# Expert ranks and one-hot matrices of the first five chunks in the sixth chunk; the second slot's first layer inside the first slot's second

### Which function is being tuned?

```python
# q, k, v: 4 x 8 x 576 x 64, window of 64 keys
x = attn(q, k, v)                      # 2304 x 512
x = ((x @ w1) * (x @ w2)) @ w3 @ w_out # 512 -> 1024 -> 1024 -> 512
logits = x @ w_gate                    # 2304 x 8
e_idx = argmax(logits, axis=1)
gate_w = softmax(logits)[token, e_idx]
eom = sigmoid(x @ w_output_gate)[token, e_idx]
for e in range(8):
    mask = e_idx == e
    h = maximum(x[mask] @ ew1[e], 0)   # 512 -> 1024
    out[mask] = gate_w[mask] * eom[mask] * (h @ ew2[e])
```

### What does the change do?

The early chain takes in five chunks (ECH = 5) and runs in the sixth, for all experts: expert choice, ranks within each expert and the matrices R of 15 tiles, which stay for the later sorting. Behind the sixth chunk only its three tiles are left to choose and rank. The base of each expert is then added to the place of the slot, not to the row in it. The low part of slot 0's rows, the second half of slot 0's ReLU (now on ScalarE), the scales' products (two halves between `h_transposes`), slot 1's first layer (between the steps f = 5 and f = 6 of slot 0's second layer) and the split of slot 1's rows (behind the tables) change their places. The buffers move to parts of xTh and xTl that earlier chunks have left, and the expert weights' first loads wait for the end of the attention.

```diff
@@ sizes and loads
-    ECH = NSUP * NCH - 2
+    ECH = NSUP * NCH - 1
...
-            sp.wait_ge(early_ok, 1)
+            sp.wait_ge(o_done, UNITS * NGRP)
@@ TensorE
                 for f in range(KF):
                     around(attend, attend_end, b, f, parity, lambda: hidden_tile(f))
-                    if cc == ECH and f == 1:
+                    if final and f == 1:
                         early_ranks()
-                    if cc == ECH and f == 4:
+                    if final and f == 4:
                         early_ids()
-                if final:
-                    x_transposes(0, bank[7])
                 for n, tt, i in row_tiles:
                     around(attend, attend_end, b, KF + i, parity, lambda: row_tile(i, n, tt))
+                    if final and i == 1:
+                        x_transposes(0, bank[7])
                     if final and i == CT:
-                        rank()
...
+                        last_ranks()
+
+
+            def ranks(cols, done):
+                n = cols.stop - cols.start
+                pe.matmul(bank[4][:, 0:n], upper[:, :], oh[:, cols], start=True, stop=True)
+                pe.matmul(bank[5][:, 0:n], ones[:, :], oh[:, cols], start=True, stop=True).then_inc(done, 1)
 
             def early_ranks():
                 pe.wait_ge(const_ok, 2)
                 pe.wait_ge(early, EARLY_OH)
-                pe.matmul(bank[4][:, 0:ET], upper[:, :], oh0[:, :], start=True, stop=True)
-                pe.matmul(bank[5][:, 0:ET], ones[:, :], oh0[:, :], start=True, stop=True).then_inc(early_rank, 1)
+                ranks(slice(0, EE), early_rank)
+
+            def last_ranks():
+                pe.wait_ge(rt, RT_OH)
+                ranks(slice(EE, TE), rt_pe)
 
             def early_ids():
-                pe.wait_ge(early, EARLY_R + ET)
+                pe.wait_ge(early, EARLY_TOK)
                 for t in range(ET):
-                    mm = pe.matmul(bank[6][:, 0:2], R0[t][:, :], tok0[:, 2 * t:2 * t + 2], start=(t == 0), stop=(t == ET - 1))
+                    pe.wait_ge(early_R, t + 1)
+                    mm = pe.matmul(bank[6][:, 0:2], R[t][:, :], tok0[:, 2 * t:2 * t + 2], start=(t == 0), stop=(t == ET - 1))
                 mm.then_inc(early_id, 1)
...
-            def routed(dst, values):
-                for t in range(NT):
-                    pe.wait_ge(rt_R, t + 1)
+            def routed(dst, values, tiles):
+                for t in tiles:
                     mm = pe.matmul(dst[:, 0:2 * NSLOT], R[t][:, :], values[:, t * 2 * NSLOT:(t + 1) * 2 * NSLOT],
                                    start=(t == 0), stop=(t == NT - 1))
-                mm.then_inc(rt_Ru, 1)
+                return mm
...
             def slot_ids():
                 pe.wait_ge(rt, RT_IDS)
-                routed(bank[6], ids)
-
-            def slot_scales():
+                pe.wait_ge(rt_R, NT - ET)
+                routed(bank[6], ids, range(NT)).then_inc(rt_Ru, 1)
+
+            def slot_scales(half):
                 pe.wait_ge(rt, RT_SCALES)
-                routed(bank[7], scales)
+                mm = routed(bank[7], scales, range(half * (NT // 2), (half + 1) * (NT // 2)))
+                if half:
+                    mm.then_inc(rt_Ru, 1)
...
                         mm = product3(bank[1 + n][:, :], xsTh[:, ks], xsTl[:, ks], wh, wl, kt == 0, kt == KD - 1)
-                        if between and (n, kt) == (1, 0):
-                            between()
                     mm.then_inc(h_done, 1)
-
-            def h_transposes(s):
+                    if between and n == 0:
+                        between()
...
                     mm.then_inc(th_done, 1)
+                    if between:
+                        between(n)
...
-                    if between and f == KF // 2 - 1:
-                        between()
+                    if between:
+                        between(f)
...
-            def second_rows():
-                x_transposes(1)
-                slot_scales()
+            def second_slot(f):
+                if f == KF // 2 - 1:
+                    x_transposes(1)
+                if f == KF - 3:
+                    hidden(1, 0)
+                    x_transposes(2)
 
             for_chunks(chunk)
 
             pe.wait_ge(xB_ok, NT + 1)
             hidden(0, 0, slot_ids)
             pe.wait_ge(xA_ok, NT + 1)
-            h_transposes(0)
-            project(0, 0, 0, second_rows)
-            hidden(1, 0)
-            x_transposes(2)
+            h_transposes(0, slot_scales)
+            project(0, 0, 0, second_slot)
             pe.wait_ge(tab_ok, 1)
             for_slots(pe, body)
@@ ScalarE
                 if final:
-                    xs_out(0, bank[7])
                     for part in range(2):
                         for p in range(NP1):
                             split_hi(0, part, p)
+                            if (part, p) == (1, 1):
+                                xs_out(0, bank[7])
...
@@ -849,12 +866,14 @@
             relu(0)
             for c in range(NP1 // 2, NP1):
                 split_hi(1, 0, c)
+            act.wait_ge(h_done, 2)
+            act.activation(h_sb[:, 512:FF], bank[2][:, :], ACT.Relu).then_inc(h_okD, 1)
             hT_out(0)
             xs_out(1)
+            relu(1)
+            xs_out(2)
             act.wait_ge(scale_ok, 1)
             y_scaled(0)
-            relu(1)
-            xs_out(2)
             act.wait_ge(tab_ok, 1)
             for c in range(NP1):
                 split_hi(1, 1, c)
@@ VectorE
                 for f in range(KF):
                     around(attend, attend_end, b, f, parity, lambda: hidden_tile(f))
-                    if cc == ECH and f == 0:
-                        early_members()
-                    if cc == ECH and f == 2:
+                    if final and f == 0:
+                        early_experts()
+                    if final and f == 2:
                         early_places()
-                    if cc == ECH and f == 6:
+                    if final and f == 5:
                         early_rows()
-                if final:
-                    xs_out(0, bank[7])
                 for n, tt, i in row_tiles:
                     if final and n == 1:
-                        for p in (2 * tt, 2 * tt + 1):
-                            split_lo(0, p // NP1, p % NP1)
+                        split_lo(0, 2 * tt // NP1, 2 * tt % NP1)
+                        if tt < CT - 1:
+                            split_lo(0, (2 * tt + 1) // NP1, (2 * tt + 1) % NP1)
+                        else:
+                            xs_out(0, bank[7])
                     around(attend, attend_end, b, KF + i, parity, lambda: row_tile(i, n, tt))
...
+            def experts(then, t0, t1):
+                n, ts = t1 - t0, slice(t0 * E, t1 * E)
+                then(dve.tensor_reduce(mx[:, t0:t1], lv[:, t0:t1, 0:E], AX.X, ALU.max))
+                then(dve.tensor_tensor(te(dl)[:, t0:t1, :], lv[:, t0:t1, 0:E], over(mx[:, t0:t1], E), ALU.subtract))
+                then(dve.tensor_scalar(cand[:, ts], dl[:, ts], 0.0, None, ALU.is_ge))
+                then(dve.tensor_tensor(te(cand)[:, t0:t1, :], te(cand)[:, t0:t1, :], under(eio, n), ALU.mult))
+                then(dve.tensor_reduce(rb[:, t0:t1], te(cand)[:, t0:t1, :], AX.X, ALU.max))
+                then(dve.tensor_tensor(te(oh)[:, t0:t1, :], te(cand)[:, t0:t1, :], over(rb[:, t0:t1], E), ALU.is_equal))
+
+            def ranks_out(then, t0, t1):
+                n, ts = t1 - t0, slice(t0, t1)
+                then(dve.tensor_tensor(te(p1)[:, ts, :], bank[4][:, 0:n * E].rearrange("p (t e) -> p t e", e=E),
+                                       excl[:, :].rearrange("p (e t) -> p t e", t=NT)[:, ts, :], ALU.add))
+                then(dve.tensor_tensor(p1[:, t0 * E:t1 * E], p1[:, t0 * E:t1 * E], oh[:, t0 * E:t1 * E], ALU.mult))
+                then(dve.tensor_reduce(rank[:, ts], te(p1)[:, ts, :], AX.X, ALU.add))
+                then(dve.tensor_copy(ranki[:, ts], rank[:, ts]))
+                then(dve.tensor_scalar(ranki[:, ts], ranki[:, ts], P - 1, None, ALU.bitwise_and))
+                then(dve.tensor_copy(rr[:, ts], ranki[:, ts]))
+                then(dve.tensor_tensor(row0[:, ts], rank[:, ts], rr[:, ts], ALU.subtract))
...
+            def early_experts():
                 dve.wait_ge(const_ok, 2)
                 dve.wait_ge(xB_ok, ET + 1)
+                experts(then_early, 0, ET)
                 assert early_step[0] == EARLY_OH
+                then_early(dve.memset(totE[:, :], 0.0))
 
             def early_places():
                 dve.wait_ge(early_rank, 1)
+                then_early(dve.tensor_copy(et(totE)[:, :, 0:ET], bank[5][:, 0:EE].rearrange("p (t e) -> p e t", e=E)))
+                then_early(dve.tensor_tensor_scan(incl[:, :], reset[:, :], totE[:, :], 0.0, ALU.mult, ALU.add))
+                then_early(dve.tensor_tensor(excl[:, :], incl[:, :], totE[:, :], ALU.subtract))
```

(136 more changed lines are left out.)

57 lines of the change are left out of this document (2 added, 55 removed).

### What does the profiler show before the change?

One profiled execution on the slowest core, in us unless ns is written; L12 is line 12 of the kernel. 1 busy time (PEld: TensorE's weight loads), 2 busy tenths in 40 slices (PEclk: granted clock), 3 DMA queues, 4 the chain that ended last, 5 costly groups with the idle time before them and its releaser, 6 DMA issues.

```text
span 738.5 us, 15143 instructions
## 1 busy us (share of the span) xinstructions
PE 709.2 (96%) x5136; PEld 645.4 (87%) x5137; DVE 330.4 (45%) x666; ACT 297.6 (40%) x720; POOL 119.5 (16%) x191
## 2 busy tenths in 40 slices
PE   5999999999999999999999998999999999999994
PEld 4889999999999989999999997778888888888883
DVE  3477554512135424552420368755456554652210
ACT  3477454522135534453211253344446444642211
POOL 5012011100011111111001001112222222222111
PEclk9999999999999999999999999999999999999998
DMA  9586111320012241201043034466265744411110
GB/s 295 178 307 222 53 48 54 102 86 1 15 51 65 59 129 38 79 23 43 1 154 132 1 103 150 151 212 227 78 222 187 235 155 156 151 36 40 38 37 29
DMA packets 48063, 80.14 MB, mean 109 GB/s; under 512 B 5325, under 2 KB 29901, under 8 KB 48016
## 3 DMA queue, kind: packets, MB, share of 16 engines
q1 hardware_dynamic: 42976, 64.01, 26.8%
q0 software_dynamic: 5040, 15.47, 6.0%
HBM read 70.03 MB, written 10.49 MB: 109 GB/s over the span
## 4 chain that ended last, share of the span: by engine, by line
PE 90%; DVE 4%; DMA 2%; ACT 2%; issue 1%; POOL 0%; SPq 0%; DVEq 0%; POOLq 0%; ACTq 0%
PE bank L450 26%; PE bank L452 25%; PE bank L451 25%; PE bank L524 3%; PE bank L648 2%; PE bank L502 2%; PE bank L514 2%; DMA w3r<-in_w3T 2%; DVE wbuf L962 1%; PE bank L626 1%; PE bank L611 1%; PE bank L462 1%; PE bank L488 0%; PE bank L484 0%; DVE w3l L900 0%
## 5 line engine op out<-in xcount | busy, mean ns | idle before, releaser
L450 PE MATMUL bank<-Wh,abh 128*128 128x272 f32 (+1 forms) x288 | 84.0, 292 | 0.0
L452 PE MATMUL bank<-Wh,abl 128*128 128x272 f32 (+1 forms) x288 | 82.1, 285 | 0.0
L451 PE MATMUL bank<-Wl,abh 128*128 128x272 f32 (+1 forms) x288 | 81.8, 284 | 0.0
L962 DVE TENSOR_TENSOR wbuf<-raw,wbuf 128x1024 f32 (+1 forms) x64 | 75.4, 1221 | 12.3 <-ACT wbuf L770 11.6
L705 ACT ACTIVATE prob<-prob,nmx 128x128 f32<-128x128 f32 x144 | 56.3, 392 | 60.7 <-DVE nmx L879 60.7
L1257 POOL TENSOR_TENSOR prob<-prob,rec 128x384 f32<-128x384 f32 x48 | 39.7, 828 | 214.0 <-DVE rec L889 210.2
L1126 DVE TENSOR_TENSOR hTl<-bank,hTh 128x512 fp32r<-128x512 f32 x44 | 28.4, 686 | 96.4 <-ACT hTh L807 96.0
L450 PE MATMUL bank<-wbuf,hTh 128*128 (+1 forms) x176 | 70.6, 401 | 0.7 <-DVE hTl L1126 0.6
L450 PE MATMUL bank<-wbuf,xsTh 128*128 (+1 forms) x176 | 70.3, 400 | 0.6 <-DVE xsTl L1001 0.6
L452 PE MATMUL bank<-wbuf,hTl 128*128 (+1 forms) x176 | 68.8, 391 | 0.0
L452 PE MATMUL bank<-wbuf,xsTl 128*128 (+1 forms) x176 | 68.6, 390 | 0.0
(11 more groups left out here) (200 smaller groups left out, 1494.4 us busy)
## 6 DMA issues: line engine op xcount, KB each, us to landing
raw<-in_expert_w SPq DMA_DIRECT2D x64, 512.0 KB, 4.6
qT<-in_qT SPq DMA_DIRECT2D x24, 192.0 KB, 2.9
kT<-in_kT SPq DMA_DIRECT2D x24, 192.0 KB, 3.4
x_rows<-x_sb POOLq DMA_DIRECT2D x18, 256.0 KB, 2.3
w3r<-in_w3T SPq DMA_DIRECT2D x8, 512.0 KB, 3.9
wo<-in_w_out SPq DMA_DIRECT2D x8, 256.0 KB, 7.3
woT<-in_w_outT SPq DMA_DIRECT2D x4, 512.0 KB, 7.4
vA<-in_v SPq DMA_DIRECT2D x16, 128.0 KB, 2.2
```

Source lines behind the costliest of these rows:

```text
L450: pe.matmul(dst, lh, rh, start=first, stop=False)
L451: pe.matmul(dst, lh, rl, start=False, stop=False)
L452: return pe.matmul(dst, ll, rh, start=False, stop=last)
L962: dve.tensor_tensor(wbuf[:, bass.ds(wcol(e, part, 1, c * PC), PC)], raw[part * NP1 + c][:, :], f32(wbuf[:, bass.ds(wcol(e, part, 0, c * PC ...
```

### What were the times without the change?

| | |
|---|---|
| time, median of 3 runs | 739.81 us (739.04 to 739.93) |
| the profiled execution's own time | 740.34 us |
| its span | 738.5 us |
| TensorE busy | 709.2 us (96%) |
| VectorE busy | 330.4 us (45%) |
| ScalarE busy | 297.6 us (40%) |
| TensorE busy in 394 to 442 us | all of it |
| TensorE busy in 442 to 490 us | 43.96 of 48 us |
| TensorE busy in 490 to 560 us | all of it |
| 12 id products of the early slot (L598) | first start 366.2, last start 367.5 us |
| elementwise products of the sixth chunk (L971) | one every 4.16 us, from 402.16 us |
| mean granted TensorE clock | 0.995 |

### What was expected?

The prediction took TensorE as the bound at the seam (442 to 490 us), waiting for VectorE's routing chain; 4.1 us gross, less about 0.5, 0.3 and 0.4, gave some 2.9 us off: 736.9 us, between 735.6 and 738.5.

### Faster or slower?

The kernel now needs 0.56% less time.

The changed kernel took 735.72 us (median of 6 runs, 735.15 to 736.87); the kernel before, beside it, 739.87 us. The ratio is 0.9944, with a 95% interval of 0.993 to 0.9958. The kernel is faster, and the time lies inside the predicted range of 735.6 to 738.5 us, 0.1 us from its lower end.

What follows compares the result with a forecast made beforehand.

Steps and rivals of the forecast that it cites:

- The waits for the one-hot matrix: At the seam, TensorE's 0.6 us wait before the ranking product should go, as the expert choice there shrinks to three tiles.
- the ReLU (1.6 us): The first ReLU's second half, on ScalarE, no longer stands behind two weight splits of 2.36 us: 1.6 us saved.
- the scales (0.7 us): At the seam, the scales should be ready before their products, saving 0.7 us.
- The move of the matrices: Most of VectorE's selection matrices leave the seam: 18 took 3.62 us, 3 are left, about 0.6 us.
- Slot 1's first layer inside slot 0's second: Placed before the last two steps of the first projection, it should hide the row split for slot 2, 0.6 us.
- the wait for slot 1's hidden rows: Of this last 0.6 us, 0.5 should survive: expert 1's splits start earlier, but so does what waits for them.
- The split of slot 1's rows, moved behind the tables: Now behind the table chain, it may leave 0.4 us of wait.
- The moved chain: Between VectorE's elementwise steps; its longest piece, some 6.7 us, delays the fourth product, but no TensorE stall was expected.
- Three id products more: Three more id products on TensorE should cost 0.3 us, as 12 took 1.3 us.

### Why was the prediction right, and where its terms were off?

The forecast was 736.9 us (735.6 to 738.5) and faster, by a sum of 2.9 us; the kernel took 735.72 us, 4.15 us less than before. The main cause is the one that was named: TensorE was the bound and waited for VectorE's routing chain between the dense part and the expert slots, and its idle time there fell from 4.04 to 1.60 us. Without a fall of the clock the stretch from the fifth chunk to the last product took 378.5 us before and 375.3 us after, 3.2 us less. Of the 4.15 us, the forecast's mechanism thus covers 3.2 us; most of the rest is TensorE's clock, which the forecast did not have. That the time still lies inside the range, 0.1 us from its end, is partly luck: a second measurement of the changed kernel gave 735.57 us, just outside.

- **The waits for the one-hot matrix (0.6 us), the ReLU (1.6 us) and the scales (0.7 us) were to go.** They went. The ReLU's place is the main part: the kernel before with that half alone moved to ScalarE took 737.98 us, 2.0 us below its 739.94 us. Back on VectorE in the changed kernel it cost 1.6 us (737.26 us). In both, part of that is the clock: the profiles give the waits 1.4 and 0.8 us of it.
- **The move of the matrices was to be the large relief, as 18 of them took 3.6 us.** That reading was wrong in its weight. Moved alone, ranks and matrices left 739.63 us, ratio 0.9996 (0.9987 to 1.0005): VectorE then idled 3.03 us for TensorE's products of the token numbers and had one weight split more before its ReLU, so the wait of 1.7 us stayed. Whatever the move adds, it adds together with the other moves, such as the scales' chain put into the time that it freed; no run prices that.
- **Slot 1's first layer inside slot 0's second was to hide 0.6 us.** With the layer behind it again that wait of 0.6 us returned, and the kernel took 736.44 us, 0.9 us more than the changed one.
- **Of the wait for slot 1's hidden rows 0.5 us was to survive.** It grew from 0.64 to 1.44 us; this term was mis-sized. TensorE comes there earlier, but expert 1's last four splits stood on ScalarE behind slot 0's scaling, which waits for TensorE. With these splits moved into ScalarE's idle 3.9 us the wait vanished and the kernel took 734.29 us.
- **The split of slot 1's rows, moved behind the tables, was to leave a wait of 0.4 us.** It left 0.16 us.
- **The moved chain was not to stall TensorE.** Right: the fourth elementwise product came 8.2 us after the third, and TensorE was busy for all of 394 to 442 us.
- **Three id products more, 0.3 us.** Right in kind, but the sum left out what the change also saves: the late ranking products have 24 columns, not 144, and from the last product before them to the next behind them pass 0.5 us (442.75 to 443.23) instead of 1.3 us (443.30 to 444.60), of which only 0.55 us was a wait. Behind them, up to the first product of slot 1's second layer, pass 36.86 us (443.23 to 480.09) instead of 39.65 us (444.60 to 484.25), 2.8 us less, while the waits in it shrank by 1.9 us. A likely part of the other 0.9 us, not tested: a product with another behind it gives way after 0.23 us, while the one before a wait is counted busy for 0.39 us, so a wait costs more than its idle time. So 3.2 us came from 2.4 us less idle time.

What the forecast did not have is TensorE's clock. Two of four profiles of the kernel before show it at half rate, 1.2 GHz, for 3.3 us between 461 and 470 us, and there the stretch from the fifth chunk to the last product is 0.6 and 1.5 us longer than with the full clock. In the profile that the forecast read, the clock was full. The mean granted clock of 71 executions of the kernel before says that 33 to 48 of them had the fall, and that of the changed kernel's 12 none had it. By estimate that is 0.5 to 0.7 us of the gain (33/71 to 48/71 of 1.05 us, the mean of 0.6 and 1.5). The Trainium skill, "TensorE: Matmul & The Clock Gate", Part 1, says that a monitor of the array's activity sets its clock to full or half rate; the two levels of the traces, products 0.23 and 0.43 us apart, agree. That TensorE's idle time has a part in the fall is shown by unread products put into three waits of the kernel before: none of 12 executions had a mean clock under 0.995, against 11 of 17 beside it, and the ratio was 0.9988 (0.9979 to 0.9997). That the ReLU's wait alone is the trigger is refuted: with it filled the kernel took 740.1 us and had the fall in one of two profiles. Which of the waits bring the fall is open. The rest of the 4.15 us, 4.15 - 3.2 - (0.5 to 0.7) = 0.2 to 0.5 us, is within what the start varies by: the first elementwise product of the fifth chunk came at 348.0 to 349.5 us in four profiles of the kernel before and at 348.3 and 348.6 us after.

### What carries over to other kernels?

Do not size a move by the work that leaves a busy engine, but by the wait that the bound engine ends first. Here 3 us of matrices taken off VectorE brought nothing that could be measured alone, since VectorE then idled 3 us for TensorE, and a ReLU of 0.7 us, taken out of its queue, was worth 2 us.

When waits are shortened, follow the next meeting of the two engines: there an operation that itself waits for the bound engine (the scaling of slot 0) held up four splits that were free to run, and swapping them gave another 1.3 us.

Take several profiles of the kernel before, when a few microseconds are at stake. The first had a slow start and the full clock, the second a quick start and the fall, and the two cancelled in the span (738.5 us twice). The mean granted clock of every timed execution tells how often such a fall comes, without more profiles.

### What did the runs show of the hardware that was not expected?

- The clock can fall after short waits: with the ReLU back on VectorE the only wait before the fall was 0.8 us, and TensorE was busy for 3.19 of the 4 us before it. The fall lasted 3.3 us and cost that profiled execution 1.7 us.
- The fall is no property of the program alone: 33 to 48 of 71 executions of the kernel before had it. TensorE's idle time before it has a part: with three waits filled by unread products none of 12 had it, with one filled 6 to 8 of 12.
- A fall of the clock can hide a wait. In the third profile of the kernel before the scales' wait of 0.7 us is missing, as the slower TensorE came to it later; the fall cost 0.65 us there (82.70 us from the sixth chunk's first product to slot 1's second layer, against 82.05 us in the mean of the two profiles with the full clock), and 1.5 us in the second profile.
- The first 15 us of one and the same program held TensorE busy for 5.86, 7.49, 6.24 and 7.35 us in four profiles of the kernel before.
